# Moving an mlp block ahead of the transposes of y, with VectorE and ScalarE reordered to match

## What was changed

From the fifth tile on TensorE does the step's first mlp block ahead of the transposes of y (so far only in the last four tiles). VectorE makes solu ahead of the sum that keeps y, and x_lo moves behind the state's decay and the sum of the factors, directly ahead of the normalising. ScalarE makes x_hi behind the variance. The amount of work is the same.

```diff
@@ ScalarE
-                if live(n, 0) and not state_ends(n):
+                if live(n, 0) and late_ln:
                     x_hi_part(n)
...
                     nc.scalar.activation(var_eps[:, :], sq_sum[:, :], ACT.Copy, scale=INV_FF1,
                                          bias=1e-6).then_inc(var_ready, 1)
-                if live(n, 0) and state_ends(n):
+                if live(n, 0) and not late_ln:
                     x_hi_part(n)
@@ VectorE
                 if live(m, 2):
                     invert_sum(m)
+                    make_solu(m, b)
                 if live(m, 1):
                     keep_y(m)
-                if live(m, 2):
-                    make_solu(m, b)
-                ends = isinstance(m, int) and state_ends(m - 1)
-                if live(m, 1) and not ends:
-                    update_state(m, b)
+                    if not (isinstance(m, int) and state_ends(m - 1)):
+                        update_state(m, b)
+                if live(m, 0):
+                    decay_state(m, b)
+                    sum_factors(m, p)
+                if live(m, 1):
                     x_lo_part(m)
-                if live(m, 0) and not state_starts(m):
-                    decay_state(m, b)
-                if live(m, 0):
-                    sum_factors(m, p)
                 if live(m, 2):
                     normalise(m, b)
-                if live(m, 1) and ends:
-                    x_lo_part(m)
@@ TensorE
-                if b % 2 == 1 and blocks and state_ends(n):
-                    at_least(pe, lnt_lo_ready, 2 * n - 2)
-                if state_ends(n):
+                if not ramp:
+                    if b % 2 == 1:
+                        at_least(pe, lnt_lo_ready, 2 * n - 2)
                     mlp1_block(b, *blocks[0][0:2])
                     blocks = blocks[1:]
                 if live(n, 0):
                     transpose_y(n)
...
-                if b % 2 == 1 and blocks and not state_ends(n):
+                if ramp and b % 2 == 1 and blocks:
                     at_least(pe, lnt_lo_ready, 2 * n - 2)
```

## The computation

```python
for t in range(S):
    cur = np.einsum('bhd,bhe->bhde', u[None] * kt, vt)
    y[:, :, t] = np.einsum('bhd,bhde->bhe', rt, state + cur)
    state = wt[:, :, :, None] * state + np.einsum('bhd,bhe->bhde', kt, vt)
...
h = x @ w_in
e = np.exp(h - h_max)
sm = e / (np.sum(e, axis=-1, keepdims=True) + 1e-09)
solu = h * sm
ln = (solu - mu) / np.sqrt(var + 1e-06) * g_ln
x = ln @ w_out
...
return (1.0 / (1.0 + np.exp(-(x @ w_gate)))) * (x @ w_val) @ w_out
```

## Where the time went without the edit

| | |
|---|---|
| median of three executions | 827.09 us (826.85 to 827.29) |
| the profiled execution | 824.08 us, its span 822.3 us |
| TensorE busy in the span | 784.1 us (95%) |
| VectorE, ScalarE, GpSimd busy | 394.7, 247.2, 187.0 us |
| TensorE busy from 100 to 340 us | 223.16 of 240 us, granted clock 1.00 |
| VectorE busy from 100 to 340 us | 187.62 of 240 us |

### Profiler output for the unedited kernel

How to read it: one execution, slowest core, us unless ns; L and a number is a source line. 1 busy time by engine, 2 the same in 40 slices (tenths; PEclk the granted TensorE clock), 3 DMA queues, 4 the chain that set the end, 5 groups by cost and what they waited for, 6 DMA issues and landing times.

```text
span 822.3 us, 16308 instructions
## 1 busy us (share of the span) xinstructions
PE 784.1 (95%) x6768; PEld 692.4 (84%) x6768; DVE 394.7 (48%) x607; ACT 247.2 (30%) x465; POOL 187.0 (23%) x210
## 2 busy tenths in 40 slices
PE   7878999999999999999999999999999999999998
PEld 6667888887888888889888888888888888888887
DVE  6877778778778777632242232223222222322222
ACT  2452333433434333352232121222122122212112
POOL 6654454545436366420000000000000000000000
PEclk9998999999999999999999999999999999999999
DMA  9632252443424435231010110101010100001001
GB/s 277 211 114 85 91 168 90 128 134 99 155 91 146 148 97 168 65 116 58 1 39 1 40 30 9 39 1 38 1 38 0 38 4 34 0 0 39 1 0 39
DMA packets 27175, 58.26 MB, mean 71 GB/s; under 512 B 2560, under 2 KB 16000, under 8 KB 27136
## 3 DMA queue, kind: packets, MB, share of 16 engines
q1 hardware_dynamic: 27136, 57.71, 21.7%
HBM read 48.26 MB, written 9.44 MB: 70 GB/s over the span
## 4 chain that ended last, share of the span: by engine, by line
PE 66%; issue 16%; POOL 11%; DVE 3%; DMA 2%; ACT 1%; SPq 0%; POOLq 0%; ACTq 0%; DVEq 0%
PE out_ps L939 6%; PE out_ps L937 6%; PE gate_ps L938 6%; PE gate_ps L939 6%; PE out_ps L938 6%; PE gate_ps L937 6%; PE val_ps L939 6%; PE val_ps L937 6%; PE val_ps L938 6%; POOL rk_sb L484 2%; POOL vrk_sb L496 2%; PE h_ps L937 2%; PE h_ps L939 2%; POOL gv_lo L445 2%; POOL vrk_sb L489 2%
## 5 line engine op out<-in xcount | busy, mean ns | idle before, releaser
L895 DVE TENSOR_TENSOR prod<-gate,val_ps 128x512 f32<-128x512 f32 x71 | 48.8, 687 | 258.5 <-ACT gate L631 258.5
L631 ACT ACTIVATE gate<-gate_ps 128x512 f32<-128x512 f32 x71 | 42.5, 599 | 277.9 <-PE val_ps L939 277.8
L939 PE MATMUL out_ps<-wo_hi,prod_lo 128*128 128x384 f32 x288 | 97.1, 337 | 0.0
L937 PE MATMUL out_ps<-wo_hi,prod_hi 128*128 128x384 f32 x288 | 97.0, 337 | 0.0
L938 PE MATMUL out_ps<-wo_lo,prod_hi 128*128 128x384 f32 x288 | 96.7, 336 | 0.0
L939 PE MATMUL gate_ps<-y_hi,gv_lo 128*128 128x512 f32 (+1 forms) x219 | 86.0, 393 | 0.0
L938 PE MATMUL gate_ps<-y_lo,gv_hi 128*128 128x512 f32 (+1 forms) x219 | 85.8, 392 | 0.0
L937 PE MATMUL val_ps<-y_hi,gv_hi 128*128 128x512 f32 (+1 forms) x219 | 84.7, 387 | 0.0
L939 PE MATMUL val_ps<-y_hi,gv_lo 128*128 128x512 f32 (+1 forms) x219 | 84.6, 386 | 0.0
L937 PE MATMUL gate_ps<-y_hi,gv_hi 128*128 128x512 f32 (+1 forms) x219 | 84.6, 386 | 0.0
L938 PE MATMUL val_ps<-y_lo,gv_hi 128*128 128x512 f32 (+1 forms) x219 | 84.6, 386 | 0.0
(11 more groups left out here) (112 smaller groups left out, 1599.0 us busy)
## 6 DMA issues: line engine op xcount, KB each, us to landing
vrk_sb<-in_vrk SPq DMA_DIRECT2D x24, 672.0 KB, 6.4
rk_sb<-in_rk SPq DMA_DIRECT2D x24, 448.0 KB, 4.0
wq_sb<-in_w SPq DMA_DIRECT2D x24, 227.5 KB, 2.8
y_scratch<-yt_sb SPq DMA_DIRECT2D x36, 128.0 KB, 2.4
y_raw<-y_scratch SPq DMA_DIRECT2D x6, 768.0 KB, 4.4
gv_raw<-in_w_gate_val SPq DMA_DIRECT2D x20, 192.0 KB, 6.2
out<-out_sb SPq DMA_DIRECT2D x5, 768.0 KB, 3.6
wo_raw<-in_w_out SPq DMA_DIRECT2D x1, 2304.0 KB, 8.9
```

The lines of the kernel that those rows point to most:

```text
L631: nc.scalar.activation(gate[:, i, :], gate_ps[i][:, :], ACT.Sigmoid).then_inc(gate_ready, 1)
L895: nc.vector.tensor_tensor(prod[:, i, :], gate[:, i, :], val_ps[i][:, :], ALU.mult).then_inc(prod_ready, 1)
L937: nc.tensor.matmul(out_ap, hi, w_hi, start=first, stop=False)
L939: return nc.tensor.matmul(out_ap, lo, w_hi, start=False, stop=last)
```

## Timing with the edit

Faster: a run takes 1.4% less time than it did.

The changed kernel takes 813.93 us (813.22 to 816.30 in 4 executions) against 826.97 us (822.51 to 827.29): a ratio of 0.986, 95% interval 0.982 to 0.990. That is 13.0 us less, and by the interval between 8.4 and 14.8 us. The forecast had been 820.0 us, 7.1 us less, within 817.8 to 823.0 us; the kernel gained more than that.

What follows compares the result with a forecast made beforehand. TensorE was taken to bound the middle of the first phase (busy 223 of 240 us), with 13.8 us of waits before y's transposes; 827.1 - 7.4 + 0.3 gives 820.0 us, range 817.8 to 823.0 us, 8 times in 10.

Steps and rivals of the forecast that it cites:

- the last four tiles: Last four steps, block already ahead: lose some tenths (0.3 us in the sum), as x_lo went behind the normalising before.
- the wait for y and the odd steps: Transposes of y, fifth to twentieth step: wait of about 0.95 us goes; odd steps keep 8 x 0.92 = 7.4 us.
- the even steps trade one wait for another: TensorE's wait before y's transposes becomes about 1.2 us before the normalised rows' transposes; even steps gain about nothing.
- the length of the normalising: Even steps: normalising (1.31 us) right behind x_lo (0.55 us) ends at about 196.4 instead of 196.2 us.
- solu ahead of keeping y: VectorE, even steps: with solu ahead of keeping y (0.56 us), the variance comes about 0.4 us sooner.
- The strongest way to the other side: Even steps: x_lo late behind state's update, decay, factors; normalising 1.6 us later, 832 us; slower overall given 0.03.

## Looking back

### Why the forecast had the direction and missed the size

The main cause of the faster time: with the mlp block ahead of the transposes of y, TensorE no longer waits about 0.9 us in each step from the fifth to the twentieth, and the eight odd steps keep this whole: 7.7 us of the 12.0 us by which the traces differ from the fifth step on. In the even steps TensorE then waits for the normalising of the layer norm, and there the earlier solu gives 0.35 us a step, 2.8 us in all, which the forecast had put at nothing. From the start of the fifth step to that of the step behind the last tile the traces differ by 12.0 us (289.59 and 277.61 us):

| where | forecast | by the traces |
|---|---|---|
| odd steps, 8 of them | 7.4 us | 7.7 us |
| even steps, the fifth tile's among them, 8 | 0 | 2.8 us |
| the last four tiles | -0.3 us | 0.7 us |
| the fifth step's product with w_in, at a granted clock of 0.68 and 0.78 (6.88 and 6.07 us to the second transposes, 4.6 in later steps) | not foreseen | 0.8 us, not tied to the change: 4.62 to 6.88 us in the six traces |

**Right: the wait for y and the odd steps.** The forecast said that VectorE keeps y before the block ends and that TensorE no longer waits. The 13.8 us in 15 waits are gone from the trace, and an odd step went from about 15.9 to 14.98 us, since a second block follows and hides all that comes behind y. With the block moved and nothing else, the two odd steps at the full clock took 15.10 and 15.13 us, so nearly all of this gain is the block's place.

**Right: the even steps trade one wait for another.** Nothing but the transposes of k and the scores lies behind the block there. TensorE's wait of about 0.9 us before y's transposes became one of 0.73 to 0.81 us before those of the normalised rows. The forecast had this second wait at about 1.2 us, which is the next point.

**Wrong, the step that failed: the length of the normalising.** The forecast put x_lo (0.55 us) and then the normalising (1.31 us by its row) behind each other, let the even steps end at 196.4 us in place of 196.2, and counted no gain. The normalising ended at 193.89 us, which is 195.86 us on the forecast's scale (with 1.97 us added, so that the product with w_in ends together in both traces): 0.35 us earlier than before, and not 0.2 us later. For the 1.31 us of that row were 0.80 us of the instruction's own time and about 0.5 us of standing still behind GpSimd's bonus (the next tile's own term of y, 0.83 us), which starts 0.07 us before it. With the bonus held back until the normalising was done, the normalising took 804 to 812 ns in all 24 tiles, and an even step fell from about 12.95 to 12.71 us. In the kernel before and in the changed one, the normalising ends 0.55 us after the bonus, whenever it starts. So x_lo ahead of it filled time that was lost in any case: with x_lo put back behind it, the even steps stayed at 12.91 to 12.98 us. The Trainium skill says in "SBUF — State Buffer", section "Who interferes with whom", that a VectorE instruction in a mode that takes both of its port pairs contends with GpSimd for the shared pair, that whichever issues first has the pair for the whole instruction while the other blocks, and that a tensor_scalar, which the normalising is, can enter such a mode. The trace agrees on who stands still: it is the normalising when the bonus starts first (1.31 for 0.80 us); which mode it ran in, no run here shows.

**Right in mechanism, dropped from the sum: solu ahead of keeping y.** The forecast had the variance about 0.4 us sooner, then lost this to x_lo. Measured from the end of the product with w_in, the variance ends after 6.11 us and not 6.46. GpSimd's power, the bonus and the normalising follow it directly, so the 0.35 us reach TensorE. With keeping y put back ahead of solu, and all else as changed, the even steps went back to 13.25 to 13.33 us, those of the kernel before, and the kernel took 818.81 us.

**Wrong in sign, small: the last four tiles.** They had the block ahead already and were to lose some tenths through x_lo. The two even ones gained 0.29 us each (12.75 to 12.46 us), and with keeping y put back ahead of solu this gain is gone (12.80 us); the odd ones gained 0.08 us. With x_lo put back behind the normalising the even ones take 12.40 us, so x_lo's place costs them 0.06 us and not some tenths. Here too a length held a wait: before, the normalising of these tiles took 0.97 us and ended 0.55 us behind a cast of GpSimd that had started 0.08 us ahead of it; behind x_lo it starts later and takes 0.80 us.

**The strongest way to the other side didn't come.** It had x_lo late behind VectorE's work on the state, and 832 us. The state's update, its decay and the sum of the factors end at 192.33 us in an even step, and x_hi at 192.31 us: x_lo was not late. The danger lay on ScalarE, as the trace of another run shows; ScalarE's order alone was in no run. With TensorE's part of the change alone the time rose to 845.41 us, since x_hi then stands ahead of the mean and the variance and waits for transposes that come a block later: TensorE waited 2.81 us at the end of each even step, and six of the eight odd steps behind got longer, up to 17.92 us, with a granted clock of 0.52 to 0.75 in the mean of the first product.

The rest, from 12.0 us in the traces to 13.0 us between the medians, is within the interval of the ratio (8.4 to 14.8 us); the start of the kernel differs by several us from one execution to the next, and its share isn't told apart further.

### What to carry to other kernels

A duration in a profile can hold a wait: before a row's length goes into a sum, compare the shortest and the median of its group (0.80 and 1.31 us here), and look what GpSimd runs at that moment if the row is VectorE's. Where an instruction ends a fixed time after another engine's, work put in front of it can be free (x_lo here: behind it the normalising had 1.07 us until that end, and needs 0.80), and time comes from what is earlier in that other engine's chain (solu, 0.35 us a step). A block moved ahead on one engine needs the in-order queues of the others to be sorted by when their inputs now come: here the move alone cost 17.6 us and with the reordering it gave 13.0.

### What the runs showed of the hardware that was not expected

VectorE and GpSimd hold each other up both ways, and the one that starts second is the one held up. Ahead of the 21st step's transposes in the changed kernel VectorE's normalising starts at 289.57 us and takes its 0.80 us. GpSimd's subtraction starts 0.18 us behind it and takes 1.50 us:

```profile
289.17 0.50 POOL L433 CAST gv_hi<-gv_raw 128x384 fp32r<-128x384 f32 x1
289.75 1.50 POOL L437 TENSOR_TENSOR gv_lo<-gv_raw,gv_hi 128x384 fp32r<-128x384 f32 x1
```

A subtraction of the same shape takes 0.99 to 1.04 us where neither a normalising nor a decay of the state is running on VectorE when it starts. Where one is, seven times in each of the two traces and all in the last four tiles, the subtraction takes 1.12 to 1.50 us and ends 0.86 to 0.87 us behind VectorE's instruction. And the state's decay on VectorE, which takes 0.33 us at its shortest, has a median of 0.70 us in the kernel before and of 1.05 us in the changed one, where 15 of the 20 start only 0.11 to 0.28 us behind GpSimd's subtraction:

```profile
190.65 1.01 POOL L445 TENSOR_TENSOR gv_lo<-gv_raw,gv_hi  x1
190.81 1.06 DVE L775 TENSOR_TENSOR state<-state,g_sb 112x192 f32<-112x192 f32 x1
```

Wherever a decay starts during such a subtraction, 15 times in each of the two traces, it ends 0.21 to 0.22 us behind it. In the changed kernel that loss is hidden: the sum of the factors behind the decay and ScalarE's x_hi still end together, at 192.33 and 192.31 us.

With TensorE's part of the change alone, TensorE waited 2.81 us ahead of each of eight odd steps, and the granted clock in the first product behind it was 0.52 to 0.75 in six of them and 1.00 in two; what tells the two from the six isn't shown. In the changed kernel, where the even steps wait about 0.8 us, the granted clock stayed at 1.00 in the mean from 100 to 300 us.
